# The half chunk of an expert's results moved ahead of the last full chunk

### What does this kernel compute?

```
x   = linear_attention(q, k, v)                   # 2304 tokens x 512
x   = (sigmoid(x @ w_gate) * (x @ w_val)) @ w_out # dense layer, hidden size 1536
e   = argmax(x @ moe2_w_gate)                     # one of 8 experts for each token
out = prob * (relu(x @ w1[e]) @ w2[e])            # expert layer, hidden size 1024
      at most 576 tokens an expert; what is over gets zeros
```

### What does the change do?

The chunks are taken in the order 0, 1, 2, half (4), 3. The seam is then full chunk 3, and the four turns stand behind the matmuls of its second half (f = 4 to 7, one behind each), where they stood behind f = 1, 3, 5 and 7 of the half chunk. A bank is chosen by place in the order. Waits, scatters and ScalarE's results follow the order. VectorE adds up the half chunk between its third and fourth piece of w1, and no longer between the turns and the units. A pad of 64 bytes a partition goes in ahead of the buffers from `h_act` on; nothing reads or writes it.

```diff
+        pad = sb("pad_128", [P, 16])
...
+        RESULTS = tuple(range(YC - 2)) + (YC - 1, YC - 2)
+        SEAM = RESULTS[-1]
+
+        def y_bank(c):
+            return y_ps[RESULTS.index(c) % 2]
...
 # GpSimd, in the loop and behind it
-                for c in range(YC):
+                for c in RESULTS:
                     scatter(i, c)
...
 # ScalarE
             def result(t, c):
                 n = chunk_rows(c)
-                act.wait_ge(y_summed, YC * t + c + 1)
-                ps, gates = y_ps[c % 2], out_slots[:, c, 1:2].bitcast(F32)
+                act.wait_ge(y_summed, YC * t + RESULTS.index(c) + 1)
+                ps, gates = y_bank(c), out_slots[:, c, 1:2].bitcast(F32)
...
-            result(0, 3)
+            result(0, RESULTS[3])
             with act.Fori(0, n) as i:
                 for k in range(KC):
                     rows_high(i + 1, k)
-                result(i, YC - 1)
+                result(i, SEAM)
                 hidden(i + 1)
                 act.wait_ge(places_fetched, 16 * (YC + 1) * i + 16 * (YC + 1))
-                for c in range(YC - 1):
+                for j, c in enumerate(RESULTS[:-1]):
                     result(i + 1, c)
-                    high(i + 2, "w1", c)
-            result(n, YC - 1)
+                    high(i + 2, "w1", j)
+            result(n, SEAM)
...
 # VectorE
             for j in range(PIECES2):
                 low(1, "w1", j)
+            last_result(0)
             with dve.Fori(0, n) as i:
                 for k in range(KC):
                     rows_low(i + 1, k)
-                last_result(i)
                 hidden(i + 1)
-                for j in range(PIECES2):
+                for j in range(PIECES2 - 1):
                     low(i + 2, "w1", j)
-            last_result(n)
+                last_result(i + 1)
+                low(i + 2, "w1", PIECES2 - 1)
...
 # TensorE
-                slots, ps = slice(P * c, P * c + n), y_ps[c % 2]
-
-                if c >= 2:
-                    pe.wait_ge(y_set[c - 2], 16 * t + 16)
+                slots, ps, at = slice(P * c, P * c + n), y_bank(c), RESULTS.index(c)
+
+                if at >= 2:
+                    pe.wait_ge(y_set[RESULTS[at - 2]], 16 * t + 16)
...
             with pe.Fori(0, n) as i:
-                result(i, YC - 1, lambda f: turn_rows(i + 1, f // 2) if f % 2 else None)
+                result(i, SEAM, lambda f: turn_rows(i + 1, f - KC) if f >= KC else None)
                 hidden(i + 1)
-                for c in range(YC - 1):
+                for c in RESULTS[:-1]:
                     result(i + 1, c)
-            result(n, YC - 1)
+            result(n, SEAM)
```

More of the change, by code:

```diff
@@ L910, in _ @@
             act.wait_ge(first_places, 16 * (YC + 1))
-            result(0, 0)
-            result(0, 1)
+            result(0, RESULTS[0])
+            result(0, RESULTS[1])
             act.wait_ge(list_ready, 2)
@@ L915, in _ @@
             high(1, "w1", 0), high(1, "w1", 1)
-            result(0, 2)
+            result(0, RESULTS[2])
             high(1, "w1", 2), high(1, "w1", 3)
-            result(0, 3)
+            result(0, RESULTS[3])
             with act.Fori(0, n) as i:
@@ L1161, in last_result @@
                 dve.wait_ge(y_parted, t + 1)
-                dve.scalar_tensor_tensor(out=y_row[0:REST, c, :], in0=y_ps[c % 2][0:REST, :], scalar=out_slots[0:REST, c, 1:2].bitcast(F32),
+                dve.scalar_tensor_tensor(out=y_row[0:REST, c, :], in0=y_bank(c)[0:REST, :], scalar=out_slots[0:REST, c, 1:2].bitcast(F32),
                                          in1=y_row[0:REST, c, :], op0=ALU.mult, op1=ALU.add).then_inc(y_set[c], 16)
@@ L1526, in _ @@
             result(0, 1, lambda f: counts() if f == 0 else None)
-            result(0, 2)
-            result(0, 3)
+            for c in RESULTS[2:-1]:
+                result(0, c)
             pe.wait_ge(list_ready, 2)
```

### What did one profiled run look like?

The page is one execution under the profiler, slowest core; times in us unless marked ns, Lnnn a source line. Parts: engine busy times, 40 slices in busy tenths (PEclk is TensorE's granted clock), DMA queues, the critical chain, the costliest instruction groups (busy, mean ns, idle before and its releaser), DMA issues.

```text
span 741.8 us, 11654 instructions
## 1 busy us (share of the span) xinstructions
PE 726.3 (98%) x4372; PEld 658.4 (89%) x4372; DVE 368.3 (50%) x887; ACT 280.5 (38%) x473; POOL 241.4 (33%) x216
## 2 busy tenths in 40 slices
PE   6999999999999999999999999999999999999996
PEld 5798899999899989999999989999988988988984
DVE  6656534553466545664365338723873533533521
ACT  3757652113344344443311141433324434423432
POOL 3568641222333333242232122252015321411212
PEclk7999999999999999999999999999999999999998
DMA  9991049940111121111100002321106451342231
GB/s 234 282 323 41 17 115 28 270 108 1 44 49 49 49 49 44 48 49 33 43 1 1 1 24 76 114 76 46 44 2 219 147 182 61 125 170 94 69 127 49
DMA packets 51015, 64.97 MB, mean 88 GB/s; under 512 B 12692, under 2 KB 39320, under 8 KB 50840
## 3 DMA queue, kind: packets, MB, share of 16 engines
q1 hardware_dynamic: 46808, 54.87, 28.5%
q0 software_dynamic: 4160, 9.48, 4.1%
HBM read 49.33 MB, written 15.00 MB: 87 GB/s over the span
## 4 chain that ended last, share of the span: by engine, by line
PE 94%; DVE 3%; issue 1%; DMA 1%; ACT 1%; SPq 0%; POOL 0%; DVEq 0%; ACTq 0%; POOLq 0%
PE val_ps L1246 9%; PE val_ps L1248 9%; PE val_ps L1247 9%; PE gate_ps L1246 8%; PE gate_ps L1248 8%; PE gate_ps L1247 8%; PE acc_ps L1353 7%; PE acc_ps L1355 7%; PE acc_ps L1354 7%; PE acc_ps L1475 4%; PE acc_ps L1477 4%; PE acc_ps L1476 4%; PE attn_ps L1282 1%; PE rank_ps L1311 1%; PE misc_ps L1311 1%
## 5 line engine op out<-in xcount | busy, mean ns | idle before, releaser
L669 POOL TENSOR_TENSOR h_lo<-h_act,h_hi 128x384 fp32r<-128x384 f32 x72 | 87.3, 1212 | 258.0 <-ACT h_hi L836 258.0
L1117 DVE TENSOR_TENSOR h_act<-val_ps,h_act 128x384 f32<-128x384 f32 x71 | 39.6, 557 | 168.5 <-PE val_ps L1248 166.3
L836 ACT ACTIVATE h_hi<-h_act 128x384 fp32r<-128x384 f32 x72 | 37.8, 525 | 224.2 <-DVE h_act L1117 224.1
L1050 DVE SCALAR_TENSOR_TENSOR product_buf<-row_buf,wr_all 128x512 bf16<-128x512 f32 x144 | 108.9, 793 | 0.2
L1246 PE MATMUL val_ps<-x_hi,wv_hi 128*128 128x384 f32 x280 | 96.1, 343 | 0.0
L1248 PE MATMUL val_ps<-x_hi,wv_lo 128*128 128x384 f32 x280 | 94.2, 336 | 0.0
L1246 PE MATMUL gate_ps<-x_hi,wg_hi 128*128 128x384 f32 x276 | 94.0, 341 | 0.0
L1247 PE MATMUL val_ps<-x_lo,wv_hi 128*128 128x384 f32 x280 | 94.0, 336 | 0.0
L1248 PE MATMUL gate_ps<-x_hi,wg_lo 128*128 128x384 f32 x276 | 92.7, 336 | 0.0
L1247 PE MATMUL gate_ps<-x_lo,wg_hi 128*128 128x384 f32 x276 | 92.5, 335 | 0.0
L1353 PE MATMUL acc_ps<-wo_hi,h_hi 128*128 128x512 f32 x216 | 88.9, 411 | 0.0
(11 more groups left out here) (262 smaller groups left out, 1496.5 us busy)
## 6 DMA issues: line engine op xcount, KB each, us to landing
w_raw<-in_moe_w SPq DMA_DIRECT2D x36, 512.0 KB, 5.0
moe_rows<-row_buf SPq DMA_DIRECT2D x18, 256.0 KB, 2.3
out_rows<-zeros SPq DMA_DIRECT2D x1, 4608.0 KB, 24.3
v_buf<-in_v SPq DMA_DIRECT2D x28, 144.0 KB, 4.2
k_buf<-in_k SPq DMA_DIRECT2D x13, 288.0 KB, 3.3
wg_raw<-in_moe_w_gate SPq DMA_DIRECT2D x6, 512.0 KB, 11.8
wv_raw<-in_moe_w_val SPq DMA_DIRECT2D x6, 512.0 KB, 12.3
wo_raw<-in_moe_w_out SPq DMA_DIRECT2D x6, 512.0 KB, 12.7
```

The source lines that it names most:

```text
L669: pool.tensor_tensor(h_lo[:, s, :], h_act[:, s, :], h_hi[:, s, :].bitcast(F32), ALU.subtract).then_inc(h_lo_set, 1)
L836: act.activation(h_hi[:, s, :], h_act[:, s, :], ACT.Copy).then_inc(h_hi_set, 1)
L1050: dve.scalar_tensor_tensor(out=product_buf[:, x % 2, :], in0=row_buf[:, g, :], scalar=1.0, in1=wr_all[:, e, :], op0=ALU.mult, op1=ALU.mult ...
L1117: dve.tensor_tensor(h_act[:, s, :], val_bank(u, f)[:, 0:T], h_act[:, s, :], ALU.mult).then_inc(gated, 1)
```

### What were the times without the change?

| What | Before |
|---|---|
| median of 3 runs | 744.52 us (741.82 to 744.62) |
| profiled execution | 743.41 us, span 741.8 us |
| PE busy | 726.3 us (98%) |
| DVE / ACT / POOL busy | 368.3 / 280.5 / 241.4 us |
| PE share of the chain that ended last | 94% |

### What did the forecast say?

TensorE, 98% busy, was taken to bound the expert part. Gains of 0.74 us at seams and about 0.5 us at the end, about 1.3 us together, led from 744.52 us to 743.2 us, range 740.9 to 745.0 us.

### Faster or slower?

Change in run time: -0.22%.

The kernel went from a median of 742.95 us (20 runs, 741.81 to 744.62) to 741.29 us (20 runs, 739.83 to 743.36). The ratio is 0.9978, with a 95% interval of 0.9971 to 0.9985: 0.22% faster, 1.66 us between the medians. The 744.52 us quoted ahead of the prediction was the median of three of those runs of before.

The account below looks back on a forecast made before the run.

Parts of the forecast that it names:

- waits at the seams: Second and third seam: third turn waits for VectorE's read, queued behind a 1.24 us low part; 0.37 us each, 0.74 us gained.
- the end: Behind the last matmul: VectorE's 0.75 us piece and about 0.1 us hand-over go, 128 rows return 0.3 us; gain about 0.5 us.
- What the new place of the turns costs: Turns at the seams: one matmul group apart, still far enough for ScalarE and VectorE to keep up; no cost counted.
- The units: An expert's units: no term given; TensorE could gain only where it waits at a seam and behind the last matmul.
- The slower side: Three seams: packed turns wait for reads, full chunk delays ScalarE; half a us to a us and a half each; 748.5 us; 0.06.
- The pad: Buffer addresses: the pad moves addresses only, matmuls are already closely paced; given nothing.

### Why was the prediction right in its sum, and which terms missed?

**Direction and size.** A gain of 1.3 us, 0.2%, was predicted, by moving the half chunk ahead of the last full chunk. The kernel became 0.22% faster (ratio 0.9978, 0.9971 to 0.9985; 1.66 us between the medians). The traces show 1.39 us from the first expert's results on. The prediction named two terms, 0.74 us for waits at the seams and about 0.5 us for the end (1.24 us together, which it rounded up to 1.3), and they measured 0.73 us and 0.60 us. That the sum held is in part luck: two terms that it left out, 0.48 us won in the units and 0.42 us lost on the turns, cancel. The forecast of 743.2 us lies 1.9 us above the measured 741.29 us, because it started from 744.52 us, a median of three runs, where that of 20 runs is 742.95 us; from 742.95 us the same 1.24 us lead to 741.7 us.

**The main cause.** The gain has three pieces of like size, and none comes from less work on TensorE. The waits at two seams (a seam is an expert's last chunk, with four turns of the next expert among its matmuls) gave 0.73 us, because VectorE's low part of the last w1 piece no longer stands ahead of its first read of a turn. The end of the program gave 0.60 us, because VectorE's last piece left the chain behind the last matmul: 0.67 us from ScalarE's piece on, less 0.07 us that this piece began later behind the last matmul. The units gave 0.48 us. Against them stand 0.42 us that the turns cost more in their new place. It is the new order that makes them: the change without the 64-byte pad took 741.92 us (ratio 0.998 to before), and the pad alone 743.04 us (0.9999), beside 743.31 us of before on the same chip.

**The wait at the seams: right in cause and size, wrong in its margin.** The prediction took it from the difference of a seam of 5.01 us and one of 4.64 us, 0.37 us, twice. With the order kept and only the split of the last w1 piece moved away from the seam, the seam measured 4.64 us. With VectorE's 1.24 us low part moved alone and ScalarE's 1.05 us high part left there, the wait was gone too, 26.41 us instead of 26.79 us for results and seam. The cause is VectorE's queue: its first read of a turned block stood behind the split. The prediction also held that in the new order the split would be over three us ahead of the first turn. It is not: in the third seam after, ScalarE's high part begins at 675.03 us and VectorE's low part ends at 677.35 us, 0.2 us ahead of the first turn and 1.09 us ahead of its first read. The wait is gone all the same, but with far less to spare.

**What the new place of the turns costs: missed.** The prediction held that the turns, one matmul group apart, would wait for nothing. That is so; the waits of TensorE list none. But it counted the turns themselves as unchanged. Results and seam of an expert take 26.57 us in the new order and 26.42 us in the old order without the wait. That is 0.15 us more at each of two seams, and the first seam, where there was no wait to win, became 0.12 us longer: 0.42 us that the sum left out. From one turn to the next it takes 0.97 us over three matmuls of a full chunk and 1.17 us over four of the half chunk. Without turns one matmul follows the other after 0.227 us in a full chunk and 0.230 us in the half chunk, so a turn adds 0.29 us in the first case and 0.25 us in the second, and four times the difference is the 0.15 us. Spreading the turns over the full chunk did not win it back (26.63 us).

**The units: missed.** The prediction had the 16 products of 288 slots with w1 unchanged. They fell from 27.24 us to 27.08 us an expert. Most of that lies at the tenth unit of each expert, which in the last one began 15.68 us behind the first before and 15.53 us behind it after. Its bank comes free only when VectorE has read the eighth unit, and VectorE was then busy with the low part of the first w2 piece, which itself waits for ScalarE's high part. The timeline of ScalarE before, the read of a unit and the high part of the first w2 piece:

```profile
694.75 0.41 ACT L867 ACTIVATE hid<-gate_ps 128x288 fp32r<-128x288 f32 x1 [1.17 <-PE gate_ps L1248]
695.18 1.06 ACT L846 ACTIVATE w_hi<-w_raw 128x1024 fp32r<-128x1024 f32 x1
```

The timeline of VectorE before, the low part of that piece and the read of the eighth unit:

```profile
696.27 1.23 DVE L1127 TENSOR_TENSOR w_lo<-w_raw,w_hi 128x1024 fp32r<-128x1024 f32 x1 [0.62 <-ACT w_hi L846]
697.41 0.45 DVE L1141 SCALAR_TENSOR_TENSOR hid<-val_ps,hid 128x288 fp32r<-128x288 f32 x1
```

The timeline of TensorE's weight loads before, at the tenth unit:

```profile
697.92 0.19 PEld L1246 LDWEIGHTS val_ps<-xd_hi,w_hi 128*128 128x128 f32 x1 [0.27 <-DVE hid L1141]
```

And after, timeline of ScalarE at the same place:

```profile
693.16 0.41 ACT L877 ACTIVATE hid<-gate_ps 128x288 fp32r<-128x288 f32 x1 [1.17 <-PE gate_ps L1259]
693.47 1.05 ACT L856 ACTIVATE w_hi<-w_raw 128x1024 fp32r<-128x1024 f32 x1
```

The split begins 0.43 us after the start of the read ahead of it before, and 0.31 us after it now. These 0.12 us pass through VectorE to TensorE, and the weight load's wait is gone from the list of after. With only VectorE's low part of the last w1 piece moved, in the old order, the late start stayed and the units took 27.21 us; with ScalarE's high part moved as well the late start was gone and they took 27.09 us. So the wait hangs on how ScalarE's work ahead of the units is laid out. What delays that one instruction by 0.12 us, more than ten us behind the seam, is not settled; no releaser stands at it.

**The end: right in kind, its parts mis-sized by little.** The prediction took VectorE's piece and its hand-over as 0.85 us and gave back 0.3 us, for which it named no row, for a scatter of 128 rows, 0.5 us in all. With that piece left out of the old order the stretch from ScalarE's last piece to the end of the span became 0.86 us shorter; 128 rows cost 0.19 us; this stretch gained 0.67 us. Of the 0.19 us, GpSimd's piece took 0.06 us (0.98 us against 0.92 us) and what follows it 0.13 us: from its end to the end of the span it took 3.16 us with 64 rows and 3.29 us with 128. The Trainium skill, "DMA: Bandwidth & Descriptors", section "Anatomy of one DMA — SWDGE (gpsimd) path", gives a DMA of this path a fixed cost, most of it the wait for the write receipt of the target memory, and beside it the time of its bytes at 436e9 bytes a second. By that figure 64 more rows of 2 KB would cost an estimated 0.30 us. The traces agree that the fixed part is much the larger one, but the rows cost less here, 0.13 us or, with GpSimd's piece, 0.19 us.

**The slower side: did not happen.** It was to come from turns that wait for the reads two before them and from ScalarE's full chunk ahead of the first unit, half a us to a us and a half at each of three seams, which makes 746.0 to 749.0 us; the 748.5 us named for it lie near the upper end. The turns waited for nothing, and ScalarE's 0.68 us for the full chunk at 681.23 us ended well before it was needed for the first unit at 682.66 us.

**The pad: right.** It was given nothing, and alone it measured a ratio of 0.9999 (0.9986 to 1.0011).

### What carries over to other kernels?

An engine that is half idle can still hold up the one that is never idle, by the order of its queue. Here a 1.24 us split on a VectorE that is 50% busy cost TensorE 0.37 us each time, and moving that one instruction took this wait away as moving a chunk did, without the 0.15 us that the turns cost in their new place; it did not give the gains in the units and at the end. When the same stretch of work shows two durations in one trace, the difference can price a wait. Here it was 0.37 us, and taking the wait away gave back 0.34 to 0.39 us, where the profile books 0.59 us of idle time on the weight load and 0.15 us on the matmul. At the end of this program it paid to put last the piece whose chain behind the last matmul has one engine less in it, although it stores twice as much: 0.86 us for the engine, 0.19 us for the rows.

### What did the runs show that was not expected?

- A transpose between the matmuls of a full chunk costs TensorE more than one between those of the half chunk, whose every second weight load is of 64 columns: a turn of three transposes adds 0.29 us there and 0.25 us here. Four turns at three seams make 0.42 us of that. Whether the 64 columns are the reason is not shown.
- One late start of 0.12 us on ScalarE came back in each of three experts of the four kernels that keep both the old order and ScalarE's high part in its old place (units of 27.18 to 27.27 us), and in none of the four others (27.07 to 27.10 us).
- What lies ahead of the expert loop scatters more than this change gives: the first unit of the second expert began between 573.09 us and 576.17 us in eight traces, though in the kernels compared hardly anything differs ahead of it.
